# Six scoring levels of gated attention: 64 queries per product, block states on one diagonal, gate products split over two engines

## The diff under test

Each level's matmul takes all 64 queries of a block instead of the 32 it needs, written contiguously; the copies out of PSUM pick the needed half. VectorE multiplies the queries of a level, and GpSimd the keys (`shrink`); the next level waits for both. ScalarE copies the scanned states of both heads into the two diagonal blocks of a cleared 112x112 matrix per block (`take_states`), and `across` uses one 112x112 matmul per block for both heads. The space for states is taken where the weights of expert 6 were loaded early, so their six loads of 256 KB are moved behind the last unit.

```diff
+    own = at("own", [P, D, NB - 1], F32, region_c - 2 * expert_bytes)
+    states = at("states", [P, NB - 1, R], F32, region_c - 2 * expert_bytes + 3 * state_bytes)
...
-            early = (E - 1) * 2 * KC
+            early = (E - 2) * 2 * KC
...
+            for b in range(2):
+                sp.wait_ge(y_done[b], UNITS)
+            load_w1(range(early, late))
 
             for j in range(EG):
                 sp.wait_ge(x_turned, (j + 1) * NC)
                 load_w2(0, j)
...
+            def shrink(n, lv):
+
+                h = 1 << (lv - 1)
+                pool.wait_ge(scored[lv], n + 1)
...
+                x = part(qk[n % RING], 2 * S, [[2 * h, S // (2 * h)], [1, h]])
+                tile, off, step = total(n, lv)
+                t = part(tile, off + step, [[2 * step, S // (2 * h)], [0, h]])
+                pool.tensor_tensor(x, x, t, ALU.mult).then_inc(shrunk[lv], 1)
...
-                            mm = pe.matmul(ps[BK * b:BK * (b + 1), a * 512 + c * HALF:a * 512 + (c + 1) * HALF],
+                            mm = pe.matmul(ps[BK * b:BK * (b + 1), a * 512 + c * BK:a * 512 + (c + 1) * BK],
                                            qk[n % RING][r, 2, t0:t0 + BK], moving(r, t0), start=True, stop=True)
...
             def level_n(n, lv):
                 pe.wait_ge(moved[lv - 1], n + 1)
+                pe.wait_ge(shrunk[lv - 1], n + 1)
                 pe.wait_ge(merged[lv - 1], n + 1)
-                h = 1 << (lv - 1)
-
-                def second(r, t0):
-                    return qk[n % RING][r, 1, t0:t0 + BK].rearrange("p (m two h) -> p m two h", two=2, h=h)[:, :, 1, :]
-
-                level(n, lv, second)
+                level(n, lv, lambda r, t0: qk[n % RING][r, 1, t0:t0 + BK])
...
             def across(n):
-                pe.wait_ge(states_made, n + 1)
+
+                pe.wait_ge(states_set, n + 1)
                 pe.wait_ge(within_done, n + 1)
                 for t in range(1, NB):
                     c, b = t // 2, t % 2
-                    for a in range(2):
-                        r = slice(HP * a, HP * a + D)
-                        mm = pe.matmul(y_at(c, b, a), state[r, :, t - 1], qk[n % RING][r, 1, t * BK:(t + 1) * BK],
-                                       start=False, stop=True, skip_group_check=True)
+                    mm = pe.matmul(y_ps[b][0:R, c * BK:(c + 1) * BK], states[0:R, t - 1, :],
+                                   qk[n % RING][0:R, 1, t * BK:(t + 1) * BK], start=False, stop=True, skip_group_check=True)
...
+            def take_states(n):
+
+                act.wait_ge(states_made, n + 1)
...
+                for a in range(2):
+                    r = slice(HP * a, HP * a + D)
+                    x = act.activation(states[r, :, r], state[r, :, :].rearrange("p d t -> p t d"), ACT.Copy)
+                x.then_inc(states_set, 1)
...
                     take_ends(n - 2)
                     take_own(n - 2)
+                    take_states(n - 2)
                 if there(n + 1):
                     take_queries(n + 1)
                 if there(n - 1):
                     merge_16(n - 1)
...
-                x = part(qk[n % RING], S + h, [[2 * h, S // (2 * h)], [S - h, 2], [1, h]])
+                x = part(qk[n % RING], S + h, [[2 * h, S // (2 * h)], [1, h]])
                 tile, off, step = total(n, lv)
-                t = part(tile, off, [[2 * step, S // (2 * h)], [step, 2], [0, h]])
+                t = part(tile, off, [[2 * step, S // (2 * h)], [0, h]])
                 dve.tensor_tensor(x, x, t, ALU.mult).then_inc(moved[lv], 1)
```

More of the change, by code:

```diff
@@ L101, in gated_attention_soft_moe_mlp @@
     k_tok = place("k_tok", [P, NC, R])
-    own = place("own", [P, D, NB - 1])
-    decay = place("decay", [P, D, NB - 1])
-    state = place("state", [P, D, NB - 1])
     last_end = top[0]
@@ L110, in gated_attention_soft_moe_mlp @@
     raw = at("raw", [P, 3, NC, 2, HP], F32, region_c - size([P, KC * FE]))
+    expert_bytes = size([P, KC * FE])
+    state_bytes = size([P, D, NB - 1])
+    own = at("own", [P, D, NB - 1], F32, region_c - 2 * expert_bytes)
+    decay = at("decay", [P, D, NB - 1], F32, region_c - 2 * expert_bytes + state_bytes)
+    state = at("state", [P, D, NB - 1], F32, region_c - 2 * expert_bytes + 2 * state_bytes)
+    states = at("states", [P, NB - 1, R], F32, region_c - 2 * expert_bytes + 3 * state_bytes)
+    assert 3 * state_bytes + size([P, NB - 1, R]) <= expert_bytes
     assert top[0] <= nc.sbuf_usable_end, (top[0], nc.sbuf_usable_end)
@@ L195, in gated_attention_soft_moe_mlp @@
         moved = [None, None] + [sem(f"moved{lv}") for lv in range(2, LEVELS + 1)]
+        shrunk = [None, None] + [sem(f"shrunk{lv}") for lv in range(2, LEVELS + 1)]
         merged_even = sem("merged_even")
@@ L199, in gated_attention_soft_moe_mlp @@
         states_made = sem("states_made")
+        states_cleared = sem("states_cleared")
+        states_set = sem("states_set")
         within_done = sem("within_done")
@@ L248, in gated_attention_soft_moe_mlp, with part @@
         TOTALS = LEVELS - 1
+        def part(tile, off, ap):
+            t = tile[0:R]
+            return bass.AP(t.tensor, t.offset + off, [list(t.ap[0])] + ap)
         by_head = [x.rearrange("b h (c p) d -> p (b h) c d", p=P) for x in (f_logit, k, q, v)]
@@ L261, in level_bank @@
             return level_ps[n % 2]
-        def level_columns(lv):
-            return LC if lv == 2 else 0
         LO_PIECES = [1, 2, 4, 6]
@@ L348, in _ @@
             sp.wait_ge(keys_turned, UNITS)
-            load_w1([early])
+            late = early + 2 * KC
+            load_w1([late])
             sp.wait_ge(scored[3], UNITS)
-            load_w1([early + 1])
+            load_w1([late + 1])
             sp.wait_ge(scored[4], UNITS)
-            load_w1([early + 2])
+            load_w1([late + 2])
             sp.wait_ge(scored[5], UNITS)
-            load_w1([early + 3])
+            load_w1([late + 3])
             sp.wait_ge(scored[6], UNITS)
-            load_w1([early + 4])
+            load_w1([late + 4])
             sp.wait_ge(own_done, UNITS)
-            load_w1([early + 5])
+            load_w1([late + 5])
+            for b in range(2):
+                sp.wait_ge(y_done[b], UNITS)
+            load_w1(range(early, late))
             for j in range(EG):
@@ L420, in products @@
                         pool.wait_ge(moved[LEVELS], n - 1)
+                        pool.wait_ge(shrunk[LEVELS], n - 1)
                         pool.wait_ge(decays_made, n - 1)
@@ L430, in products, with there @@
                                    ALU.mult).then_inc(totals_made, 1)
-            for n in range(UNITS):
-                for lv in range(3, LEVELS + 2):
-                    products(n, lv)
+            def shrink(n, lv):
+                h = 1 << (lv - 1)
+                pool.wait_ge(scored[lv], n + 1)
+                if lv == 2:
+                    pool.wait_ge(pairs_made, n + 1)
+                else:
+                    pool.wait_ge(totals_made, n * TOTALS + (lv - 2))
+                    pool.wait_ge(shrunk[lv - 1], n + 1)
+                x = part(qk[n % RING], 2 * S, [[2 * h, S // (2 * h)], [1, h]])
+                tile, off, step = total(n, lv)
+                t = part(tile, off + step, [[2 * step, S // (2 * h)], [0, h]])
+                pool.tensor_tensor(x, x, t, ALU.mult).then_inc(shrunk[lv], 1)
+            def there(n):
+                return 0 <= n < UNITS
+            for n in range(-1, UNITS + 2):
+                if there(n - 1):
+                    shrink(n - 1, 4)
+                if there(n):
+                    products(n, 3)
+                    shrink(n, 2)
+                if there(n - 1):
+                    shrink(n - 1, 5)
+                    shrink(n - 1, 6)
+                if there(n):
+                    products(n, 4)
+                    shrink(n, 3)
+                    products(n, 5)
+                    products(n, 6)
+                    products(n, 7)
+                if n == 0:
+                    pool.memset(states[:], 0.0).then_inc(states_cleared, 1)
             for n in range(FF // 512):
@@ L468, in level @@
             def level(n, lv, moving):
-                ps, cols = level_bank(n), HALF
+                ps = level_bank(n)
                 for c in range(NC):
@@ L485, in level_1 @@
                     pe.wait_ge(merged[LEVELS], n - 1)
-                def even(r, t0):
-                    return qk[n % RING][r, 0, t0:t0 + BK].rearrange("p (m two h) -> p m two h", two=2, h=2)[:, :, 0, :]
-                level(n, 1, even)
+                level(n, 1, lambda r, t0: qk[n % RING][r, 0, t0:t0 + BK])
             def level_2(n):
@@ L509, in level_n @@
                 pe.wait_ge(moved[lv - 1], n + 1)
+                pe.wait_ge(shrunk[lv - 1], n + 1)
                 pe.wait_ge(merged[lv - 1], n + 1)
-                h = 1 << (lv - 1)
-                def second(r, t0):
```

(56 more changed lines are left out.)

## What the kernel has to compute

```python
def _attn_ref(q, k, v, f_logit):            # B, H, S, D = 4, 8, 768, 48
    f = 1.0 / (1.0 + np.exp(-f_logit))
    state = np.zeros((B, H, D, D), dtype=np.float32)
    for t in range(S):
        state = f[:, :, t, :, None] * state + np.einsum('bhd,bhe->bhde', k[:, :, t], v[:, :, t])
        y[:, :, t] = np.einsum('bhd,bhde->bhe', q[:, :, t], state)
    return y

x = attention output as (3072 tokens, 384)
x = _moe_ref(x, phi, w1, w2)                # soft mixture: 8 experts of 4 slots, 384 -> 1024 -> 384
return _moe2_ref(x, w_in, w_out)            # h = x @ w_in; (h - tanh(h)) @ w_out, 384 -> 2048 -> 384
```

## Where the time went without the edit

| what | value |
|---|---|
| median of 3 runs | 584.54 us |
| the profiled execution | 584.34 us, its span 582.6 us |
| PE busy | 522.3 us (90%), 8,921 matmul records |
| DVE (VectorE) / ACT (ScalarE) / POOL (GpSimd) busy | 400.7 / 217.7 / 47.6 us |
| chain that ended last | PE 78%, issue 6%, DVE 5%, DMA 4%, ACT 4% |
| PE level matmuls, L476 | 3,840 records, 90.6 us busy |
| PE `across` matmuls, L566 | 704 records, 38.7 us busy |
| DVE products of queries and keys, L1005, 112x768 | 952 ns each |
| POOL product of 112x192, L429 | 544 ns each |
| from 100 to 180 us | PE busy 70.14 of 80 us, DVE 58.07, ACT 36.22, POOL 10.95, granted PE clock 0.77 |
| from 320 to 340 us | DMA engines fully busy, 391 GB/s |

### One profiled run, no edit

The page is one execution under the profiler, slowest core; times in us unless marked ns, Lnnn a source line. Parts: engine busy times, 40 slices in busy tenths (PEclk is TensorE's granted clock), DMA queues, the critical chain, the costliest instruction groups (busy, mean ns, idle before and its releaser), DMA issues.

```text
span 582.6 us, 20447 instructions
## 1 busy us (share of the span) xinstructions
PE 522.3 (90%) x8921; PEld 464.1 (80%) x8921; DVE 400.7 (69%) x574; ACT 217.7 (37%) x398; POOL 47.6 (8%) x117
## 2 busy tenths in 40 slices
PE   4689778798997889899989858999999999999997
PEld 3578777697897778787773317999999999999997
DVE  2578678668586776876274249877777777777773
ACT  3135345345453453543465034232232232322322
POOL 6111111111011111110000010000000000000000
PEclk9999789859577895957999996999999999999999
DMA  7645566456455664412179980001010010100101
GB/s 123 113 110 117 123 140 137 103 119 138 104 116 119 139 140 100 109 52 77 56 239 366 389 305 1 1 8 47 0 54 0 0 54 0 54 0 0 55 1 54
DMA packets 122172, 56.26 MB, mean 97 GB/s; under 512 B 102256, under 2 KB 115568, under 8 KB 121712
## 3 DMA queue, kind: packets, MB, share of 16 engines
q1 hardware_dynamic: 122096, 55.11, 35.9%
HBM read 50.38 MB, written 4.72 MB: 95 GB/s over the span
## 4 chain that ended last, share of the span: by engine, by line
PE 78%; issue 6%; DVE 5%; DMA 4%; ACT 4%; SPq 3%; DVEq 0%; ACTq 0%
PE level_ps L476 12%; PE turn_ps L446 9%; PE y_ps L566 6%; PE level_ps L782 6%; PE level_ps L783 6%; PE level_ps L784 6%; PE y_ps L782 6%; PE y_ps L784 6%; PE y_ps L783 6%; DMA w_out_raw<-in_moe_w_out 3%; PE y_ps L554 3%; PE level_ps L505 3%; PE turn_ps L526 2%; PE turn_ps L762 2%; PE level_ps L762 2%
## 5 line engine op out<-in xcount | busy, mean ns | idle before, releaser
L476 PEld LDWEIGHTS level_ps<-qk 48*64 48x64 f32 x3840 | 83.2, 170 | 18.1 <-issue 17.4
L476 PE MATMUL level_ps<-qk 48*64 48x32 f32 x3840 | 90.6, 249 | 4.1 <-issue 3.7
L1005 DVE TENSOR_TENSOR qk<-qk,totals 112x768 f32<-112x768 f32 x64 | 61.0, 952 | 40.4 <-PE level_ps L476 40.4
L1238 DVE TENSOR_TENSOR g_lo<-g,g_hi 128x512 fp32r<-128x512 f32 x96 | 66.5, 693 | 3.3
L446 PE MATMUL turn_ps<-ident,raw 128*112 128x128 f32 x288 | 59.9, 365 | 9.4 <-DMA raw<-in_f_logit 4.8
L782 PE MATMUL level_ps<-w_out_hi,g_hi 128*128 128x384 f32 x192 | 65.9, 343 | 0.9 <-DVE g_lo L1238 0.9
L783 PE MATMUL level_ps<-w_out_lo,g_hi 128*128 128x384 f32 x192 | 65.7, 342 | 0.0
L784 PE MATMUL level_ps<-w_out_hi,g_lo 128*128 128x384 f32 x192 | 65.4, 340 | 0.0
L782 PE MATMUL y_ps<-w_out_hi,g_hi 128*128 128x384 f32 x192 | 65.3, 340 | 0.0
L783 PE MATMUL y_ps<-w_out_lo,g_hi 128*128 128x384 f32 x192 | 64.5, 336 | 0.0
L784 PE MATMUL y_ps<-w_out_hi,g_lo 128*128 128x384 f32 x192 | 64.5, 336 | 0.0
(11 more groups left out here) (139 smaller groups left out, 773.2 us busy)
## 6 DMA issues: line engine op xcount, KB each, us to landing
w_sb<-in_moe_w SPq DMA_DIRECT2D x48, 256.0 KB, 3.5
w_first<-in_moe_w SPq DMA_DIRECT2D x4, 1536.0 KB, 7.6
raw<-in_f_logit SPq DMA_DIRECT2D x32, 144.0 KB, 3.3
raw<-in_q SPq DMA_DIRECT2D x32, 144.0 KB, 3.1
raw<-in_k SPq DMA_DIRECT2D x32, 144.0 KB, 2.9
vt<-in_v SPq DMA_DIRECT2D x32, 144.0 KB, 3.0
w_second<-in_moe_w SPq DMA_DIRECT2D x3, 1536.0 KB, 13.0
out_rows_dram<-out_rows SPq DMA_DIRECT2D x24, 192.0 KB, 1.9
```

Of the source, the lines that this page charges most:

```text
L476: mm = pe.matmul(ps[BK * b:BK * (b + 1), a * 512 + c * HALF:a * 512 + (c + 1) * HALF], qk[n % RING][r, 2, t0:t0 + BK], moving(r, t0), star ...
L1005: dve.tensor_tensor(x, x, t, ALU.mult).then_inc(moved[lv], 1)
L1238: dve.tensor_tensor(g_lo[ft % 4][:, :], g[ft % 2][:, :], g_hi[ft % 4][:, :].bitcast(F32), ALU.subtract).then_inc(parts_done, 1)
```

## Expected

The prediction took TensorE itself to bound the attention. It summed 584.5 us, 3 us for the attention units and 3 us for expert 6's later weights to 590 us, between 577 and 602 us.

## On the chip

New time over old: 1.0379, so slower.

The changed kernel takes 602.56 us in the median of 10 runs (600.7 to 610.0); the kernel before, run beside it, takes 581.41 us (10 runs). The ratio is 1.0379, with a 95% interval from 1.033 to 1.0427: 3.8% slower, where 1% was forecast. In this document medians are over all runs of a kernel, and ratios over those runs that lie within 1.5% of its fastest.

What follows compares the result with a forecast made beforehand.

Steps and rivals of the forecast that it cites:

- a saving of 0.3 us a unit: State step in the attention: -0.8 us a unit from fewer matmuls, some 0.5 us given back waiting for ScalarE's copies.
- Half as many state matmuls take 1.4 us in place of 2.26 us: State matmuls on TensorE: half as many, each over the whole array, should save 0.8 us a unit.
- The sum a unit, +0.2 us: Attention units: queries, state matmuls and wait for copies together add about +0.2 us a unit, +3 us in all.
- ScalarE's two copies take 1.3 us a unit, and 0.5 us of that comes back as a wait: State step: copies of about 1.3 us behind the scan delay TensorE some 0.5 us at full clock, nothing at low.
- 64 queries cost 0.5 us a unit: Level matmuls on TensorE: 0.95 us against 0.85 us a level at full clock; five levels make +0.5 us a unit.
- GpSimd's half fits: Products in the attention: GpSimd's half, an estimated 1.1 us, fits into other work between two levels of a unit.
- VectorE's freed time is off the path: Products in the attention: the 0.4 us each halved product frees on VectorE, five times a unit, is off the path.
- Expert 6's weights add 3 us behind the attention: Loads behind the attention: 1.57 MB in saturated traffic at 391 GB/s add 4 us, less up to 1 us idle queue.
- The way to the other side: TensorE in the attention: 44 fewer weight loads and matmuls could save 1 us a unit, giving 574 us; faster: chance 0.25.

## Afterwards

### Why the prediction was wrong

The main cause of the measured outcome is the state step with both heads on one diagonal. With it put back alone, and everything else of the change kept, the kernel took 569.1 us; with it 602.6 us. It costs 33 us, about half by the joint matmul and half by ScalarE's copies, and it hides a gain of 2% (ratio 0.9795, interval 0.9738 to 0.9853) that the 64 queries bring by themselves. The forecast of 590 us (577 to 602) had the size wrong, and two of its terms the wrong sign. Its direction was luck: what it added were 0.5 us a unit for the wider queries, which the runs showed to be a gain, and 3 us for the later weights, of which at most 0.5 us came; the state step stood in it as a saving of 0.3 us a unit.

- **Half as many state matmuls take 1.4 us in place of 2.26 us: this step failed.** 22 records over the whole array took 2.21 us at the full clock and 4.16 us at the low one, against 2.21 and 2.51 us of the 44 small ones. The estimate took a saving from the count of instructions and asked neither what one 112x112 record costs at the full clock nor what it costs at the low one, at which five of the nine state steps of the kernel before between 100 and 260 us ran. The kernel before already had a price for a whole-array step in both clocks: 0.79 and 1.46 us for six records of transposes from start to start, a factor of 1.85, where the small state matmuls only had 1.14. The kernel that kept ScalarE's copies and the waits for them, but had small matmuls, had a ratio of 1.0088 (1.0033 to 1.0142) to the kernel before; the joint matmul took it to 1.0379, another 17 us. With the joint matmul kept and the copies left out, so that the contribution of earlier blocks is missing from the output, four runs took 577.3 to 595.1 us, 8 to 26 us above the 569.1 us with small matmuls.
- **The sum a unit, +0.2 us: this step failed too.** By its own terms, 0.5 for the queries, -0.8 for the matmuls and 0.5 for the wait, +0.2 us holds only where the wait counts, at the full clock. At the low clock, where it put the wait at nothing, the terms give -0.3 us. With about half of the units at each, they nearly cancel; the 3 us in all count every unit as one at the full clock.
- **ScalarE's two copies take 1.3 us a unit, and 0.5 us of that comes back as a wait, in the full-clock units: right mechanism, mis-sized.** They took 2.29 us (1145 ns each), and where TensorE waited for them it was 1.2 us each time, eight times between 40 and 250 us (9.5 us). Two copies of 528 columns at the rate of a copy of 768 (811 ns) would be 1.1 us, but these read the state with the innermost step 44 bytes apart. With small matmuls and the copies only waited for, the kernel took 589.2 us against 569.1 us without them (ratios 1.0088 and 0.9795); with the copies made and not waited for by TensorE, 573.7 us (0.9946). So both the wait and ScalarE's occupation cost, 17 us together by the ratios and 20 us by the medians. The Trainium skill, "ScalarE: Activation LUTs", section "What ACT_TABLE_LOAD costs", gives 186 ns + 0.833 ns per element for such an instruction, which would make an estimated 626 ns for 528 elements; the traces, with 1145 ns, do not agree for this access. The Trainium skill, "SBUF — State Buffer", section "Door 1: The DMA port swizzle", says that reads are at full rate only while they stay within lines of 16 bytes; that would explain it, but no run here varied the step alone.
- **64 queries cost 0.5 us a unit: this step failed, with the wrong sign.** They cost nothing at full clock (0.7 us from start to start for a level's 24 matmuls, with 64 and with 32) and raised the granted clock between 40 and 260 us from 0.79 to 0.91. Added to the kernel before alone they gave 569.3 against 580.5 us. With 32 contiguous queries the time stayed at 580.4 us and the clock at 0.79, beside 578.3 us of the kernel before, so it is the columns and not the read pattern. The Trainium skill, "TensorE: Matmul & The Clock Gate", section "Part 1: The HAM clock gate (the "warmup" mystery)", says that the array's clock is released by activity, not lowered by it; the traces here agree in direction (the low clock follows a standstill of 1.9 us, and in the one pair of units compared it lasted about 6 us with twice the columns and 16 us without, though TensorE had no idle time in its rows over those 16 us).
- **GpSimd's half fits, and VectorE's freed time is off the path: right for most levels.** The key products took 1060 ns in the mean behind levels 3 to 6 (1.1 us forecast), but 1715 ns behind level 2, and no wait of TensorE names them. VectorE's half took 560 ns in the median but up to 1390 ns beside GpSimd, 718 ns in the mean, so less was freed than the halving promised. The 64 queries without the split and the later weights took 569.3 us, the whole change without its state step 569.1 us. The two together are worth nothing that runs with intervals of about 1% show.
- **Expert 6's weights add 3 us behind the attention: this step failed.** They were put into the stretch that looked saturated. But the weights of the second round, whose loads end it, wait in the queue for the weighted sums of the tokens, and the expert's 1.5 MB pass before those are ready: the stretch from there to the end of the wait was 38.2 us against 37.7 us. The DMA engines' share was 0.45 from 300 to 320 us, ahead of that stretch, so there was room.
- **The way to the other side, shorter standstills of TensorE by fewer instructions: shorter, but no gain.** The changed kernel, with 352 fewer weight loads and as many fewer matmuls, stands still for "issue" for 16.3 us between 40 and 250 us, against 21.5 us before and 28.5 us with the state step put back. But with 32 contiguous queries, and as many instructions as the kernel before, it was 15.6 us, so the count does not set them alone. The two kernels with the longest standstills, 28 us each, were the fastest, at 569 us; what their 2% goes with is the clock and not the gaps. Why TensorE stands still there, and why it does less at a lower clock, stays open.

### What to carry to other kernels

Price a merged matmul by a row of the same array shape, at each clock that the stretch runs at: in a stretch at the low clock, one record over the whole array (112x112 weights, 64 columns) cost 189 ns where two of 48x48 weights cost 114 ns together, and at the full clock both cost 100 ns. A step that is put between a scan and its reader costs its own length, and also delays all that stands behind it on its engine: here two copies of 1145 ns cost 17 us in all over 16 units. See first whether the copy can be left out. If small matmuls leave TensorE at the low clock, columns that aren't needed can be free and even pay, as here (569.3 against 580.5 us, clock 0.91 against 0.79 in the attention): check the granted clock of the stretch.

### What the runs showed of the hardware

- 64 moving columns in place of 32 in 48x64 tiles: the same 0.7 us from start to start for 48 records at full clock, and a mean granted clock of 0.946 in place of 0.906 over the profiled execution.
- A ScalarE copy of 48x528 float32 read with steps of 44 bytes: 1119 to 1165 ns. Copies of 112x768 took 810 ns.
- VectorE's product of 112x384, which now starts together with GpSimd's on the same scores, took 532 to 1390 ns, 560 in the median and 718 in the mean. The scan took 1243 to 1259 ns before and up to 1591 ns beside GpSimd's products. The Trainium skill, "GPSIMD Engine Reference", section "1. Specifications", says that GpSimd shares its way to SBUF with VectorE where an instruction of VectorE has two inputs there; the traces agree.
- GpSimd's product of 112x384 behind level 2, which reads every fourth column of the gates, took 1.93 to 2.19 us in the nine units in which it ran beside VectorE's scan over most of the scan's length, and 1.17 to 1.24 us in the other seven. Those of the later levels took 865 to 1229 ns.
